# Attention in blocks of two tiles: the order of each engine's work

### What is the reference?

```python
q_assign = np.argmax(np.einsum('bhsd,hcd->bhsc', q_n, c_n), axis=-1)
k_assign = np.argmax(np.einsum('bhsd,hcd->bhsc', k_n, c_n), axis=-1)
mask = q_assign[:, :, :, None] == k_assign[:, :, None, :]
scores = np.where(mask, scale * np.matmul(q, k.transpose(0, 1, 3, 2)), -1e9)
attn = np.exp(scores - np.max(scores, axis=-1, keepdims=True))
attn = attn / (np.sum(attn, axis=-1, keepdims=True) + 1e-09)
x = np.matmul(attn, v)                  # then reshaped to (1536, 512)
x = softplus(x @ w_in) @ w_out          # softplus written with log1p
out = rational(x @ m_w_in) @ m_w_out    # P(h) / Q(h), a cubic over a quadratic
```

### Which lines change?

The step of one tile becomes the step of a block of two, in the programs of all engines. TensorE's block is: the scores of both tiles, the transposes of tile 2i - 3, a part of the value products, the transposes of tile 2i - 2, with the cluster work of the next pair between them in blocks 0 and 3. The other engines' work is put in a matching order; the cluster search on VectorE goes in five parts over blocks 0 to 2, the context's high and low parts are moved, and SyncE loads one weight piece after the next pair's operands are placed. The work itself is the same. Left out below are `mask_rows` and the loops over blocks, which only take their parts one at a time.

```diff
 TILES = 2 * QT
 HALF = S // 2
 CHUNKS = B * S // HALF
-VFIRST = 10
+BLOCKS = TILES // 2
+VFIRST = 5
 LAG = 3
 SCALE = 1.0 / float(np.sqrt(D))
 BIG = float(2.0 ** 60)
...
                 if g + 1 < PAIRS:
-                    for i in range(2):
-                        sp.wait_ge(win_ready, 2 * g + 1 + i)
-                        stage_piece(i, w1[2 * g + 2 + i])
+                    sp.wait_ge(win_ready, 2 * g + 1)
+                    stage_piece(0, w1[2 * g + 2])
                     sp.wait_ge(scored, TILES * g + TILES)
                     place(1, g + 1)
                     place_masks(1, g + 1)
+                    sp.wait_ge(win_ready, 2 * g + 2)
+                    stage_piece(1, w1[2 * g + 3])
...
-            def att_step(g, t, ahead=True):
-                scale_probs(g, t)
-                if ahead and t == 2:
+            def att_block(g, i, ahead=True):
+                scale_probs(g, 2 * i)
+                scale_probs(g, 2 * i + 1)
+                if ahead and i == 1:
                     set_centroids(g + 2)
-                if ahead and t == 4:
+                if ahead and i == 2:
                     low_k(g + 1)
-                if t in (2, 8):
-                    low_of_piece(2 * g + t // 8, t // 8)
+                if i in (3, 4):
+                    low_of_piece(2 * g + i - 3, i - 3)
...
-            def context_hi(g, h):
+            def context_hi(g, h, half):
                 act.wait_ge(pv_done, 2 * g + h + 1)
-                for half in range(2):
-                    to, at = out_row(h, 0), out_row(h, half)
-                    act.activation(x_hi[to:to + D, bass.ds(x_col(g, half), HALF)], bank_o[at:at + D, h, 0:HALF],
-                                   ACT.Copy).then_inc(ctx_hi, 1)
-
-            def att_step(g, t, first=False, ahead=True):
-                odd = t % 2 == 1
-                if odd and not (first and t < LAG):
-                    copy_turned(g, t - LAG)
-                exps(g, t)
-                if not odd and not (first and t < LAG):
-                    copy_turned(g, t - LAG)
-                if ahead and t == 0:
+                to, at = out_row(h, 0), out_row(h, half)
+                act.activation(x_hi[to:to + D, bass.ds(x_col(g, half), HALF)], bank_o[at:at + D, h, 0:HALF],
+                               ACT.Copy).then_inc(ctx_hi, 1)
+
+            def att_block(g, i, first=False, ahead=True):
+                one, two = 2 * i - LAG, 2 * i - LAG + 1
+                if not first and i == 2:
+                    context_hi(g - 1, 0, 0)
+                if i == 5:
+                    high_piece(2 * g + 1, 1, g + 1)
+                if not (first and one < 0):
+                    copy_turned(g, one)
+                exps(g, 2 * i)
+                if ahead and i == 0:
                     copy_scores(g + 1)
-                if t in (2, 8):
-                    high_piece(2 * g + t // 8, t // 8, g + 1)
-                if not first and t in (3, 9):
-                    context_hi(g - 1, t // 9)
-                if ahead and t == 4:
+                if not first and i == 2:
+                    context_hi(g - 1, 0, 1)
+                exps(g, 2 * i + 1)
+                if i == 0:
+                    high_piece(2 * g, 0, g + 1)
+                if not first and i == 4:
+                    context_hi(g - 1, 1, 0)
+                if not (first and two < 0):
+                    copy_turned(g, two)
+                if ahead and i == 1:
                     high_k(g + 1)
-                if ahead and t == 5:
+                if ahead and i == 2:
                     high_q(g + 1)
-                if ahead and t == 7:
-                    mask_rows(g + 1)
+                if ahead and i == 3:
+                    mask_rows(g + 1, 0)
+                    mask_rows(g + 1, 1)
+                if not first and i == 4:
+                    context_hi(g - 1, 1, 1)
...
                     dve.tensor_reduce(cl_max[:], scores, AX_X, ALU.max).then_inc(cl_chain, 1)
+                if part == 1:
                     dve.wait_ge(cl_chain, 3 * g + 1)
                     dve.tensor_tensor(cl_is[:], scores, groups(cl_max[:]), ALU.is_equal).then_inc(cl_read, 1)
-                if part == 1:
+                if part == 2:
                     dve.wait_ge(cl_read, g + 1)
                     dve.tensor_tensor(cl_is[:], cl_is[:], rank[:].unsqueeze(1).broadcast_to([P, 4 * QT, C]),
                                       ALU.mult).then_inc(cl_chain, 1)
-                if part == 2:
+                if part == 3:
                     dve.wait_ge(cl_chain, 3 * g + 2)
                     dve.tensor_reduce(cl_first[:], cl_is[:], AX_X, ALU.max).then_inc(cl_chain, 1)
-                if part == 3:
+                if part == 4:
...
-            def att_step(g, t, first=False, ahead=True):
-                late = not (first and t < 1)
-                odd = t % 2 == 1
-                row_max(g, t)
-                if late:
-                    guard(g, t - 1)
-                if odd and not (first and t < LAG):
-                    copy_turned(g, t - LAG)
-                if late:
-                    inverse(g, t - 1)
-                if not odd and not (first and t < LAG):
-                    copy_turned(g, t - LAG)
-                if ahead and t == 2:
+            def context_lo(g, h, half):
+                to, at = out_row(h, 0), out_row(h, half)
+                cols = bass.ds(x_col(g, half), HALF)
+                dve.wait_ge(ctx_hi, 4 * g + 2 * h + half + 1)
+                dve.tensor_tensor(x_lo[to:to + D, cols], bank_o[at:at + D, h, 0:HALF],
+                                  x_hi[to:to + D, cols].bitcast(F32), ALU.subtract).then_inc(ctx_lo, 1)
+
+            def att_block(g, i, first=False, ahead=True):
+                one, two = 2 * i - LAG, 2 * i - LAG + 1
+                row_max(g, 2 * i)
+                if not (first and i == 0):
+                    guard(g, 2 * i - 1)
+                    inverse(g, 2 * i - 1)
+                row_max(g, 2 * i + 1)
+                if not (first and one < 0):
+                    copy_turned(g, one)
+                guard(g, 2 * i)
+                inverse(g, 2 * i)
+                if ahead and i == 0:
                     find_cluster(g + 1, 0)
-                if ahead and t == 3:
+                if ahead and i == 1:
+                    find_cluster(g + 1, 2)
+                if not first and i in (2, 5):
+                    context_lo(g - 1, i // 5, 0)
+                    context_lo(g - 1, i // 5, 1)
+                if ahead and i == 3:
+                    low_q(g + 1, 0)
+                    low_q(g + 1, 1)
+                if not (first and two < 0):
+                    copy_turned(g, two)
+                if ahead and i == 0:
                     find_cluster(g + 1, 1)
-                if ahead and t == 5:
-                    find_cluster(g + 1, 2)
-                if ahead and t == 6:
+                if ahead and i == 1:
                     find_cluster(g + 1, 3)
-                if not first and t in (4, 10):
-                    context_lo(g - 1, t // 10)
-                if ahead and t in (7, 8):
-                    low_q(g + 1, t - 7)
+                if ahead and i == 2:
+                    find_cluster(g + 1, 4)
...
-            def att_step(g, t, first=False, scoring=True, ahead=True):
-
-
+            def att_block(g, i, first=False, scoring=True, ahead=True):
+                one, two = 2 * i - LAG, 2 * i - LAG + 1
                 if scoring:
-                    scores(g, t)
-                if t % 2 == 0 and not (first and t < VFIRST):
-                    third = (t - VFIRST) % TILES // 2
-                    values(g if t >= VFIRST else g - 1, third // 3, third % 3, ahead)
-                if ahead and t == 0:
+                    scores(g, 2 * i)
+                    scores(g, 2 * i + 1)
+                if not (first and one < 0) and (scoring or one < 0):
+                    turn(g, one)
+                if ahead and i == 0:
                     cluster_scores(g + 1)
-                if ahead and t == 1:
+                if not (first and i < VFIRST):
+                    third = (i - VFIRST) % BLOCKS
+                    values(g if i >= VFIRST else g - 1, third // 3, third % 3, ahead)
+                if ahead and i == 0:
                     turn_scores(g + 1)
-                if ahead and t == 7:
+                if ahead and i == 3:
                     turn_clusters(g + 1)
-                if not (first and t < LAG) and t - LAG < (TILES if scoring else 0):
-                    turn(g, t - LAG)
+                if not (first and two < 0) and (scoring or two < 0):
+                    turn(g, two)
...
```

More of the change, by code:

```diff
@@ L382, in _ @@
             for g in range(PAIRS):
-                for t in range(TILES):
-                    att_step(g, t, ahead=g < PAIRS - 1)
+                for i in range(BLOCKS):
+                    att_block(g, i, ahead=g < PAIRS - 1)
             pool.wait_ge(ctx_lo, 4 * PAIRS + 4)
```

(40 more changed lines are left out.)

### Where does the old version spend its time?

How to read it: one execution, slowest core, us unless ns; L and a number is a source line. 1 busy time by engine, 2 the same in 40 slices (tenths; PEclk the granted TensorE clock), 3 DMA queues, 4 the chain that set the end, 5 groups by cost and what they waited for, 6 DMA issues and landing times.

```text
span 815.5 us, 13549 instructions
## 1 busy us (share of the span) xinstructions
PE 771.5 (95%) x4337; PEld 666.4 (82%) x4337; DVE 540.8 (66%) x1055; ACT 493.1 (60%) x973; POOL 334.0 (41%) x352
## 2 busy tenths in 40 slices
PE   3799999899899999999999999989998999999997
PEld 1656666666665999999999999989997999999996
DVE  3868888888876663433343355567887667877885
ACT  3767777777776433433343343366776777777774
POOL 2545545545544780000000036655444444454443
PEclk9999999999999999999999999999999999999999
DMA  6566466466451230000000034410001001000001
GB/s 183 115 153 154 104 161 150 107 161 161 96 124 62 78 104 1 2 1 1 0 0 0 0 100 122 114 52 1 1 1 39 1 1 39 0 0 23 15 0 39
DMA packets 24465, 50.26 MB, mean 62 GB/s; under 512 B 3952, under 2 KB 6000, under 8 KB 24432
## 3 DMA queue, kind: packets, MB, share of 16 engines
q1 hardware_dynamic: 24400, 49.81, 23.7%
q10 hardware_dynamic: 32, 0.05, 0.0%
HBM read 26.25 MB, written 3.15 MB: 36 GB/s over the span
## 4 chain that ended last, share of the span: by engine, by line
PE 74%; DVE 10%; ACT 6%; issue 5%; DMA 1%; POOL 1%; ACTq 1%; SPq 0%; DVEq 0%; POOLq 0%
PE bank_s L1074 28%; PE bank_t L1031 14%; PE bank_o L1031 14%; PE bank_t L955 6%; PE bank_o L973 5%; PE bank_s L931 4%; DVE el_q L863 3%; DVE neg_max L706 2%; DVE el_q L856 1%; DVE el_p L859 1%; ACT el_r L621 1%; ACT el_r L619 1%; ACT probs L492 1%; PE bank_o L907 1%; ACT clT L485 1%
## 5 line engine op out<-in xcount | busy, mean ns | idle before, releaser
L351 POOL TENSOR_SCALAR probs<-probs,row_inv 128x768 f32<-128x768 f32 x96 | 92.3, 962 | 126.3 <-DVE row_inv L719 126.3
L492 ACT ACTIVATE probs<-bank_s,neg_max 128x768 f32<-128x768 f32 x96 | 86.4, 900 | 36.1 <-DVE neg_max L706 35.5
L417 POOL TENSOR_TENSOR el_q<-el_a,el_v 128x384 f32<-128x384 f32 x64 | 66.2, 1034 | 91.7 <-ACT el_v L600 91.7
L955 PEld LDWEIGHTS bank_t<-ident,probs 128*128 128x128 f32 x576 | 63.6, 142 | 47.8 <-issue 29.0
L397 POOL TENSOR_TENSOR win_lo<-stage,win_hi 128x512 fp32r<-128x512 f32 x16 | 21.3, 1332 | 192.1 <-DVE win_hi L813 192.1
L706 DVE TENSOR_REDUCE neg_max<-bank_s 128x1 f32<-128x768 f32 x96 | 91.3, 951 | 10.8 <-PE bank_s L931 8.9
L931 PE MATMUL bank_s<-k_op,q_op 80*128 80x384 f32 (+1 forms) x384 | 93.9, 366 | 3.8 <-DMA k_op<-clT 2.3
L955 PE MATMUL bank_t<-ident,probs 128*128 128x128 f32 x576 | 82.9, 280 | 12.7 <-ACT probsT L503 12.1
L1074 PE MATMUL bank_s<-g_hi,wout_hi 128*128 128x384 f32 x256 | 86.1, 336 | 0.0
L1031 PE MATMUL bank_o<-x_hi,win_lo 128*128 (+1 forms) x256 | 86.1, 336 | 0.0
L1031 PE MATMUL bank_t<-x_hi,win_lo 128*128 (+1 forms) x256 | 86.1, 336 | 0.0
(11 more groups left out here) (110 smaller groups left out, 1708.6 us busy)
## 6 DMA issues: line engine op xcount, KB each, us to landing
stage<-in_w SPq DMA_DIRECT2D x32, 256.0 KB, 3.1
stage<-in_m SPq DMA_DIRECT2D x32, 256.0 KB, 2.7
k_op<-k_hi SPq DMA_DIRECT2D x32, 192.0 KB, 3.3
q_op<-q_hi SPq DMA_DIRECT2D x16, 384.0 KB, 4.8
raw_q<-in_qT SPq DMA_DIRECT2D x8, 384.0 KB, 3.3
raw_k<-in_kT SPq DMA_DIRECT2D x8, 384.0 KB, 4.0
k_op<-k_lo SPq DMA_DIRECT2D x16, 192.0 KB, 5.0
q_op<-q_lo SPq DMA_DIRECT2D x16, 192.0 KB, 5.2
```

Source lines behind the costliest of these rows:

```text
L351: pool.tensor_scalar(probs[:, t % 4], probs[:, t % 4], row_inv[:, t % 4:t % 4 + 1], 1.0, ALU.mult, ALU.mult).then_inc(normed, 1)
L417: pool.tensor_tensor(el_q[:, f % 4], el_a[:, f % 2], el_v[:, f % 2], ALU.mult).then_inc(r_den, 1)
L492: act.activation(probs[:, t % 4].rearrange("p (i n) -> p i n", i=2), bank_s[:, 2 * (t % 2):2 * (t % 2) + 2, 0:HALF], ACT.Exp, bias=neg_max ...
L955: last = pe.transpose(bank_t[:, i, j * P:(j + 1) * P], probs[:, t % 4, k:k + P], ident[:])
```

### What were the times without the change?

| | |
|---|---|
| time, median of 3 runs | 816.38 us (815.26 to 817.37) |
| the profiled execution: its time, its span | 817.26 us, 815.5 us |
| TensorE busy (weight loads) | 771.5 us, 95% (666.4 us, 82%) |
| VectorE, ScalarE, GpSimd busy | 540.8, 493.1, 334.0 us |
| VectorE: one row maximum; one copy of a turned bank | 951 ns x96; 553 ns x96 |
| ScalarE: one exponential of a tile | 900 ns x96 |
| GpSimd: one scaling of a tile | 962 ns x96 |

### What happened to the run time?

The edit saved 1.4% of the run time.

The kernel takes 804.99 us after the change (median of 4 runs, 803.32 to 805.02), against 816.52 us before (815.26 to 817.37): a ratio of 0.9862, 95% interval 0.9837 to 0.9888, or 11.5 us won. The profiled execution's span is 803.2 us, 12.3 us shorter than before.

What follows compares the result with a forecast made beforehand. The prediction took TensorE to set the pace in attention, busy 27.90 of 30 us. Of 2.1 us idle per pair it expected 1.3 won, some 10 us over eight pairs, giving 806 us, range 798 to 817.

Steps and rivals of the forecast that it cites:

- The copies have only 0.87 us, and blocks give them 1.44 and 1.74: Attention, ScalarE's copies of transposed tiles: every other tile's have 0.87 us; blocks give 1.44 (value products) and 1.74 us (both scores).
- It removes no TensorE work: 4.44 us per block: TensorE in attention: a block still needs 2 x 0.87 + 1.44 + 2 x 0.63 = 4.44 us.
- At most 2.1 us idle per pair can be won: TensorE in attention: only the idle 2.1 us per pair can be won, about 17 us over eight pairs.
- VectorE will be about half a microsecond late where a block has the context's low part or the last cluster step; 1.3 us won per pair: Attention blocks with that extra VectorE work: first copy about half a microsecond late, so 1.3 us per pair is won.
- Some 10 us in all, 806 us, with the MLPs untouched: Whole kernel: some 10 us won in attention, 806 us predicted; the MLP stages, beyond 300 us, unchanged.
- The way to a slower kernel that the prediction named: Attention: VectorE's two reductions in a row hold each block 0.4 us more; 19 us lost, 17 won, near 819; slower 0.13.

### Why was the prediction right, and where its steps were off?

**The main cause.** The change won 11.5 us (816.52 to 804.99) because TensorE no longer waits in the attention for ScalarE's copies of transposed tiles and for the cluster search. Counted by the starts of TensorE's groups, a pair of heads held 1.7 us of waiting for copies and 1.1 us for cluster work, 0.9 of it at the cluster transposes; after the change both are gone, 1.6 us of waiting for VectorE's copies has come in their place, and a pair takes 29.0 us where it took 30.4.

**The two halves need each other.** With the cluster search alone moved one tile earlier, in single steps, the kernel took 813.83 us, 2.6 less than before. With the blocks alone and the side work at its old tiles it took 819.04 us, 2.6 more than before; the runs of that kernel with the highest granted clock took 816.1 to 817.6, so some of the 2.6 comes with the clock, but there is no gain. With blocks and the search moved, and the context's high part left where it was, it took 803.83 us, the whole gain. In the run with blocks alone the copies caused TensorE no wait, but the search's last step stood behind both row maxima of its block, took 1.56 us instead of 0.56 beside an instruction of GpSimd's, and made the cluster transposes 3.05 us late in each pair. In the run with the search alone the search's wait went, and a part of it came back as waits for copies (6.4 to 8.7 us from 60 to 200 us).

**"The copies have only 0.87 us, and blocks give them 1.44 and 1.74": right, though the sizes were 0.80, 1.44 and 1.49.** One tile's scores ahead of transposes take 0.80 us from start to start, and two tiles' scores together 1.49. In the worst place of before ScalarE did the context's high part (0.99 us) and an exponential (0.90 us) ahead of a copy that TensorE wanted; the next transposes came 2.03 us after the scores' start, not 0.80. Clearing the way for that copy in single steps, by moving the context part (with the search moved as well), did not help: the exponential ahead of the copy then waited 0.93 us for VectorE's maximum, VectorE waited 1.16 us for the context part that had been moved away from it, and the kernel took 822.07 us. The room between the transposes did help, with the context at either place.

**"It removes no TensorE work: 4.44 us per block": nearly right.** Unhindered, the block after took 4.31 us. The sum of the prediction took each step at its common distance; in single steps some were shorter too (scores before transposes 0.80 us, not 0.87). By the starts a pair without its waits went from about 27.6 to 27.4 us, so some 0.2 us of the 1.4 come from the order itself: the scores of two tiles run on into each other (1.49 us, not 2 x 0.80 or more), and most of that is lost again, as a tile's transposes take 0.75 us ahead of the values and only 0.63 or less ahead of scores.

**"At most 2.1 us idle per pair can be won": the idle time was mis-sized.** Busy time said 27.90 of 30 us; by the starts, before had about 2.8 us of waiting per pair (1.2 + 0.4 + 0.1 at copies, 0.9 at the cluster transposes, 0.2 at the transposes of the cluster scores). The modelled ends of matmuls cover the first part of each wait: the profile gives 1.07 us for the wait that the starts put at 1.23, and 0.79 for one of 0.95. The Trainium skill, in "Perfetto Trace Analysis", section "Identifying the Most-Contended Engine", says that TensorE's busy share is no good measure of how close it is to its peak, since its instructions are pipelined. This trace agrees in that the share hid a part of the waiting: 93% busy before, which leaves 7%, with 9% of a pair spent waiting (2.8 of 30.4 us).

**"VectorE will be about half a microsecond late where a block has the context's low part or the last cluster step; 1.3 us won per pair": the place was half right and the size too small.** Of the waits for VectorE's copies after, 0.2 and 0.5 us fall in block 3, behind just these two in block 2. But 0.7 and 0.2 follow in block 4, behind VectorE's low part of q, which the prediction didn't name. Its two halves took 1.95 us, not 1.1, as the change laid them beside GpSimd's low part of k. With GpSimd's part moved away the kernel took 802.24 us, 2.75 us less in the medians (the intervals of the two ratios overlap), and a pair 28.7 us. The sum came out near the 1.4 us per pair that were measured by luck in part: the waits taken away were 0.7 us larger than forecast (2.8, not 2.1) and the waits brought in 0.8 us larger (1.6, where 1.3 of 2.1 leaves 0.8), and the two errors cancel.

**"Some 10 us in all, 806 us, with the MLPs untouched": right.** In the traces the kernel was 2.3 us ahead after the first pair, five steady pairs gave 7.1 us, the remaining pairs brought it to 13.0 us at the first product of the MLPs, and the MLPs took 0.7 us more, which leaves 12.3 us of span. The way to a slower kernel that the prediction named, VectorE late behind its two maxima in a row, with 819 us, is near what the blocks did with the search at its old tiles, though in one wait of 3 us per pair, a third of it the slow step beside GpSimd, and not in six small ones. That this kernel measured 819.04 us is chance: a part of it came with the lower clock, which the prediction didn't have.

### What carries over to other kernels?

When one engine sets the pace and another has to empty a small buffer for it, lay the pace-setter's longest other work between two uses of that buffer, and look at what stands ahead of the emptying in the other engine's program: here a copy behind an exponential behind a maximum. A new order moves every deadline, so the side work has to be placed anew with it; the order alone won nothing (2.6 us lost, some of it to a lower clock), and with one chain of side work moved it won 11.8. Count such an engine's waits by the starts of its groups, as busy time hides part of each.

### What did the runs show of the hardware that was not expected?

VectorE's instructions with two inputs in SBUF took longer beside GpSimd's. In the kernel after, the half of q's low part that began beside GpSimd's low part of k took 1.49 us and the other half 0.55, and GpSimd's next instruction, the scaling, took 1.59 us instead of 0.91. With the blocks and the old search the cluster comparison took 1.56 us, and 0.56 in the kernel after, and it ended 0.4 us after the GpSimd instruction that it overlapped (165.21 and 164.80 us). The Trainium skill, in "SBUF — State Buffer", section "Who interferes with whom", says that a VectorE instruction with two SBUF inputs contends with a GpSimd instruction that reads SBUF, that the shared ports are an exclusive lock, and that the order of issue decides who is held up. This trace agrees: GpSimd's instruction had begun first and kept its 1.80 us, and what VectorE's comparison lost, 1.0 us, is near the 1.15 us that the GpSimd instruction still ran after it began. The kernel before had it in small: the same comparison took 0.86 us there, beside the last 0.4 us of the same GpSimd instruction.

With the blocks and the old search the granted clock fell to half, 1.2 GHz, in two of the five steady pairs. Windows of that run, with the columns named above (the granted clock is the third last):

```profile
96.00:98.00 2.00, 0.77 (x6) 0.10 (x2) 1.93 (x7) 1.64 (x3) 1.48 (x2) 1.00 0.67 131
98.00:100.00 2.00, 0.26 (x1) 0.27 (x2) 2.00 (x3) 0.34 (x2) 2.00 (x2) 0.70 0.00 0
100.00:102.00 2.00, 2.00 (x10) 2.00 (x10) 1.22 (x3) 0.69 (x2) 0.77 (x1) 0.50 0.48 102
102.00:104.00 2.00, 2.00 (x8) 2.00 (x8) 1.28 (x2) 1.02 (x2) 0.00 (x0) 0.50 0.47 98
```

TensorE was busy 1.03 us of the 4 from 96 to 100 us, in which the clock fell, and after that without a pause at half the clock. The pairs with the lower clock took 33.44 and 32.16 us, the others 30.70: 2.7 and 1.5 us came on top of the wait of 3 us. The other pairs had the same wait and kept the full clock, 2.4 GHz: in one of them TensorE was busy 1.02 us of the 4 from 162 to 166 us, and the clock stayed at 1.00. What made the difference stays open.
